# Attention scores per head in fp32, each head of a pair in its own half of TensorE's rows

## The diff under test

Each pair of heads now occupies 112 rows: the first head rows 0 to 47, the second rows 64 to 111; rows 48 to 63 are a gap. Each head's scores are one fp32 matmul over its own 48 rows, in every unit. The spread q, the high and low parts of q and k, and the instructions that made them are gone. The scores of a pair's two heads go to two banks, so a chunk's scores are complete in one slot. Outputs go one slot forward, and write another bank. The mask of a chunk is made in one slot. q, k and alpha come from the host with the gap filled in.

```diff
-R = 2 * D
+ODD = 64
+R = ODD + D
+HR = (slice(0, D), slice(ODD, R))
...
-        def score_bank(n, half):
-            return m.hps[1] if first(n) and half == 1 else bank[BSC]
+        def score_bank(n, two):
+            if two == 0:
+                return bank[BSC]
+            return m.hps[1] if first(n) else bank[BY]
+
+        def y_bank(n):
+            return bank[BY] if first(n) else bank[BSC]
...
 # ScalarE, side_one
-                if slot in (2, 5):
-                    spread_q(n, slot // 3 + 1)
-                if slot in (3, 6) and not in_fp32(n):
-                    round_k(n, slot // 3)
-                if slot in (3, 6, 9):
-                    copy_y(n, slot // 3 - 1, par)
-                if slot == 10 and more:
-                    spread_q(n + 1, 0)
+                if slot in (2, 5, 8):
+                    copy_y(n, slot // 3, par)
...
 # VectorE
-            def mask(n, c, half):
-                use = 2 * (UT * n + c) + half
-                dve.wait_ge(sc_summed, use + 1)
-                dve.tensor_tensor(probs[half][:, :, :], score_bank(n, half)[:, :].rearrange("p (h t) -> p h t", h=4),
-                                  causal[:, None, :].to_broadcast([P, 4, P]), ALU.mult).then_inc(sc_masked, 1)
+            def mask(n, c):
+                dve.wait_ge(sc_summed, UT * n + c + 1)
+                for two in range(2):
+                    dve.tensor_tensor(probs[two][:, :, :],
+                                      score_bank(n, two)[:, :].rearrange("p (h t) -> p h t", h=PAIRS),
+                                      causal[:, None, :].to_broadcast([P, PAIRS, P]), ALU.mult).then_inc(sc_masked, 1)
...
-                if slot in (3, 6) and not in_fp32(n):
-                    split_qk(n, slot // 3)
...
 # TensorE, scores
-                for h in range(2):
-                    to = score_bank(n, half)[:, h * 2 * P:(h + 1) * 2 * P]
-                    qs = [q[:, 2 * half + h, :, :].rearrange("p two t -> p (two t)")
-                          for q in ([q_whole[:, 0, :, :, :]] if in_fp32(n) else q_diag)]
-                    if in_fp32(n):
-                        op = pe.matmul(to, k_div[:, 2 * half + h, c, :], qs[0], start=True, stop=True)
-                    else:
-                        op = split_matmul(pe, to, [k[:, 2 * half + h, :] for k in k_part], qs, True, True)
+                for h in range(PAIRS):
+                    for two in range(2):
+                        op = pe.matmul(score_bank(n, two)[:, h * P:(h + 1) * P], k_div[HR[two], h, c, :],
+                                       q_mul[HR[two], h, c, :], start=True, stop=True)
                 op.then_inc(sc_summed, 1)
...
 # TensorE, outputs
+                pe.wait_ge(sc_masked, 2 * g + 2)
                 for h in range(PAIRS):
-                    if h % 2 == 0:
-                        pe.wait_ge(sc_masked, 2 * g + h // 2 + 1)
-                    y = bank[BY][:, h * 2 * D:(h + 1) * 2 * D]
+                    y = y_bank(n)[:, h * 2 * D:(h + 1) * 2 * D]
...
-                        op = pe.matmul(y, probs[h // 2][:, 2 * (h % 2) + two, :], v_pad[:, c, h, two, :],
+                        op = pe.matmul(y, probs[two][:, h, :], v_pad[:, c, h, two, :],
...
 # TensorE, side_one
-                    scores(n, c, 0)
+                    scores(n, c)
                 if slot in (2, 5, 8):
...
-                    scores(n, c, 1)
-                if slot in (3, 6, 9):
-                    outputs(n, c - 1, par)
+                    outputs(n, c, par)
...
 # TensorE, first unit
             for c in range(UT):
-                scores(0, c, 0)
+                scores(0, c)
                 if c > 0:
                     transpose_k(0, 0, c)
-                scores(0, c, 1)
                 increments(0, 0, c)
                 outputs(0, c, 0)
...
 # host
+    def channels_first(a, gap):
+        rows = np.full((B, PAIRS, R, S), gap, a.dtype)
+        for two in range(2):
+            rows[:, :, HR[two]] = a.transpose(0, 1, 3, 2)[:, two::2]
+        return rows
```

More of the change, by code:

```diff
@@ L246, in pipeline @@
             xn_one = sb1("xn_one", [P, UT, DM])
[L247 to L250, removed]
+            spare = sb1("spare", [R, 6, 512])
             v_pad = sb1("v_pad", [P, UT, PAIRS, 2, 2 * D])
@@ L271, in pipeline @@
             excess = xn_one[0:R, 0:2, :].bitcast(mybir.dt.bfloat16).rearrange("p a c -> p (a c)")
[L273 to L280, removed]
+            step_v, step_state, step_product, step_head = (
+                spare[:, i, 0:PAIRS * D].rearrange("p (h e) -> p h e", h=PAIRS) for i in range(4))
+            step_in = spare[:, 4, 0:3 * PAIRS].rearrange("p (i h) -> p i h", i=3)
+            step_out = spare[0:1, 5, 0:2 * PAIRS * D].rearrange("p (two h e) -> p two h e", two=2, h=PAIRS)
         u_front = sb("u_front", [P, UT, DM])
@@ L334, in pipeline @@
         k_ready = sem("k_ready")
-        q_diag_ready = sem("q_diag_ready")
-        k_rounded = sem("k_rounded")
-        qk_split = sem("qk_split")
         kT_summed = sem("kT_summed")
@@ L421, in in_fp32 @@
             return isinstance(n, int) and n < 2
-        def splits_before(n, c):
-            return UT * (n - 2) + c
-        def score_bank(n, half):
-            return m.hps[1] if first(n) and half == 1 else bank[BSC]
+        def score_bank(n, two):
[4 more added lines that the diff above has]
+            return bank[BY] if first(n) else bank[BSC]
         def xT_bank(u, k):
@@ L579, in _ @@
             pool.affine_select(out=head_rows[:, 1:2], in_=head_rows[:, 1:2], compare_op=ALU.is_ge, fill=0.0,
-                               base=-D, pattern=[[0, 1]], channel_multiplier=1).then_inc(head_rows_done, 1)
+                               base=-ODD, pattern=[[0, 1]], channel_multiplier=1).then_inc(head_rows_done, 1)
             pool.memset(v_pad[:, :, :, :, :], 0.0).then_inc(pads_filled, 1)
@@ L622, in token_by_token @@
                 pool.reg_mov(moves_due, 0)
+                step(pool.memset(step_v[32:ODD, :, :], 0.0))
                 def of_head(two):
@@ L639, in token_by_token @@
                             "p c h d -> (p c) h d")
-                        move(pool.dma_start(step_v[two * D:(two + 1) * D, :, :], v_row.to_broadcast([D, PAIRS, D])))
+                        move(pool.dma_start(step_v[HR[two], :, :], v_row.to_broadcast([D, PAIRS, D])))
                     def spread(i):
@@ L712, in _ @@
         def _(act):
[L714 to L729, removed]
             def clamp(n, c):
@@ L777, in copy_y @@
                     act.wait_ge(stored[par], 16 + 8 * (n - par))
-                act.activation(x[par][:, c, :], bank[BY][:, 0:DM], ACT.Copy).then_inc(x_ready, 1)
+                act.activation(x[par][:, c, :], y_bank(n)[:, 0:DM], ACT.Copy).then_inc(x_ready, 1)
             def high_xT(u, par, k, scale=1.0):
@@ L783, in high_xT, with side_one @@
                                scale=scale).then_inc(xT_high, 1)
-            def side_one(b, par, slot, more=True):
+            def side_one(b, par, slot):
                 n = 2 * b + par
@@ L790, in side_one @@
                     check_range(n, par)
-                if slot in (2, 5):
-                    spread_q(n, slot // 3 + 1)
-                if slot in (3, 6) and not in_fp32(n):
-                    round_k(n, slot // 3)
-                if slot in (3, 6, 9):
-                    copy_y(n, slot // 3 - 1, par)
-                if slot == 10 and more:
-                    spread_q(n + 1, 0)
+                if slot in (2, 5, 8):
+                    copy_y(n, slot // 3, par)
                 for k in TRANSPOSES_ONE.get(slot, ()):
                     high_xT(n, par, k, g_col[:, k:k + 1])
-                if slot == 11 and more:
-                    round_k(n + 1, 0)
             def fold_up(n, kind):
@@ L842, in _ @@
             act.activation(act_warm[:, :], limits[:, 0:1], ACT.Copy)
-            act.wait_ge(head_rows_done, 3)
-            spread_q(0, 0)
             copy_kT(0, 0, 0)
             clamp(0, 2)
-            spread_q(0, 1)
             check_range(0, 0, (0,))
@@ L851, in _ @@
             check_range(0, 0, (1,))
-            spread_q(0, 2)
             split.high(act, ONE_W[0])
@@ L869, in side_zero @@
             def side_zero(j):
-                if j == 1:
-                    spread_q(1, 0)
                 for slot in DELAYED.get(j, (j,)):
@@ L887, in _ @@
                 m.act_relu(act, NU - 2, j)
-                side_one(B - 1, 1, j, False)
+                side_one(B - 1, 1, j)
                 if j == 5:
@@ L995, in scale_q @@
                     dve.wait_ge(y_summed, UT * (n - 1) + c + 1)
-                    dve.wait_ge(q_diag_ready, UT * (n - 1) + c + 1)
                 dve.wait_ge(F_scanned, UT * n + c + 1)
@@ L1015, in prepare_k @@
                 scale_k(n, c)
-            def split_qk(n, c):
-                q = splits_before(n, c)
-                dve.wait_ge(q_diag_ready, UT * n + c + 1)
+            def mask(n, c):
```

(55 more changed lines are left out.)

## The computation

```python
# q, k, v, alpha: (B, H, S, D) = (4, 8, 768, 48)
for t in range(S):
    state = alpha[:, :, t, :, None] * state + np.einsum('bhd,bhe->bhde', k[:, :, t], v[:, :, t])
    y[:, :, t] = einsum('bhd,bhde->bhe', q[:, :, t], state)
x = y as (B, S, H * D)
xn = (x - mean) / sqrt(var + 1e-6) * g_ln
x = x + relu(xn @ w_ch1) @ w_ch2                 # 384 -> 1536 -> 384
u = x + real(fft(fft(x, axis=1), axis=2))        # then the same MLP with other weights
```

## Where the time went without the edit

| | before |
|---|---|
| median of runs | 795.99 us |
| profiled execution, own time | 795.89 us |
| its span | 794.4 us |
| granted TensorE clock, mean | 1.00 |
| TensorE busy (weight loads) | 99% (98%) |
| VectorE busy | 62% |
| ScalarE busy | 32% |
| GpSimd busy | 9% |
| chain that ended last | PE 94%, DVE 4% |

### One profiled run, no edit

How to read it: one execution, slowest core, us unless ns; L and a number is a source line. 1 busy time by engine, 2 the same in 40 slices (tenths; PEclk the granted TensorE clock), 3 DMA queues, 4 the chain that set the end, 5 groups by cost and what they waited for, 6 DMA issues and landing times.

```text
span 794.4 us, 13368 instructions
## 1 busy us (share of the span) xinstructions
PE 785.1 (99%) x5014; PEld 779.5 (98%) x5014; DVE 489.5 (62%) x1061; ACT 257.6 (32%) x480; POOL 72.8 (9%) x119
## 2 busy tenths in 40 slices
PE   7999999999999999999999999999999999999998
PEld 7899999999999999999999999999999999999998
DVE  7894876858858768588587775436543564342422
ACT  5672342233413423424234332212221222111211
POOL 2234000000000000000001300210012000300000
PEclk9999999999999999999999999999999999999999
DMA  8825231042122320422313511120002100000000
GB/s 179 179 81 133 58 90 31 31 90 51 29 70 59 87 71 31 109 77 75 130 48 109 193 66 51 45 100 31 1 31 72 59 0 8 22 0 31 1 31 30
DMA packets 60363, 51.37 MB, mean 65 GB/s; under 512 B 26524, under 2 KB 60060, under 8 KB 60316
## 3 DMA queue, kind: packets, MB, share of 16 engines
q1 hardware_dynamic: 60316, 50.74, 23.4%
HBM read 41.29 MB, written 13.37 MB: 69 GB/s over the span
## 4 chain that ended last, share of the span: by engine, by line
PE 94%; DVE 4%; issue 0%; DMA 0%; ACT 0%; POOL 0%; DVEq 0%
PE h L44 13%; PE h L46 12%; PE h L45 12%; PE acc L46 12%; PE acc L44 12%; PE acc L45 12%; PE side_bank L1401 5%; PE side_bank L44 3%; PE side_bank L45 3%; PE side_bank L46 3%; PE side_bank L1397 2%; PE side_bank L1409 2%; PE side_bank L1378 2%; PE side_bank L1363 1%; PE side_bank L1341 1%; DVE F_inv L986 1%
## 5 line engine op out<-in xcount | busy, mean ns | idle before, releaser
L121 DVE SCALAR_TENSOR_TENSOR hT_low<-h,hT_high 128x384 fp32r<-128x384 f32 x192 | 106.5, 555 | 169.2 <-ACT hT_high L116 168.1
L44 PE MATMUL h<-xnT_high,w_high 128*128 128x384 f32 x576 | 198.3, 344 | 0.5 <-DVE xnT_low L1073 0.3
L116 ACT ACTIVATE hT_high<-h 128x384 fp32r<-128x384 f32 x192 | 94.1, 490 | 314.0 <-PE h L46 313.5
L44 PE MATMUL acc<-w_high,hT_high 128*128 128x384 f32 x576 | 193.7, 336 | 0.0
L46 PE MATMUL h<-xnT_high,w_low 128*128 128x384 f32 x576 | 193.7, 336 | 0.0
L45 PE MATMUL h<-xnT_low,w_high 128*128 128x384 f32 x576 | 193.1, 335 | 0.0
L46 PE MATMUL acc<-w_high,hT_low 128*128 128x384 f32 x576 | 192.8, 335 | 0.0
L45 PE MATMUL acc<-w_low,hT_high 128*128 128x384 f32 x576 | 192.4, 334 | 0.0
L44 PEld LDWEIGHTS h<-xnT_high,w_high 128*128 128x128 f32 x576 | 108.5, 188 | 1.0 <-issue 0.5
L45 PEld LDWEIGHTS h<-xnT_low,w_high 128*128 128x128 f32 x576 | 108.5, 188 | 0.2
L45 PEld LDWEIGHTS acc<-w_low,hT_high 128*128 128x128 f32 x576 | 108.2, 188 | 0.0
(11 more groups left out here) (132 smaller groups left out, 955.0 us busy)
## 6 DMA issues: line engine op xcount, KB each, us to landing
stage<-w_dram SPq DMA_DIRECT2D x24, 384.0 KB, 3.3
x_scratch<-x_unit SPq DMA_DIRECT2D x8, 576.0 KB, 3.0
a_in<-alpha_dram SPq DMA_DIRECT2D x7, 576.0 KB, 5.5
q_in<-q_dram SPq DMA_DIRECT2D x7, 576.0 KB, 7.8
k_in<-k_dram SPq DMA_DIRECT2D x7, 576.0 KB, 8.5
v_pad<-v_dram SPq DMA_DIRECT2D x14, 288.0 KB, 4.9
xb<-x_scratch SPq DMA_DIRECT2D x4, 576.0 KB, 4.1
xb<-x_turned SPq DMA_DIRECT2D x4, 576.0 KB, 6.7
```

The lines of the kernel that those rows point to most:

```text
L44: pe.matmul(out, wh, xh, start=start, stop=False)
L116: act.activation(self.hT[0][:, j % H_SLOTS, :], self.hps[j % H_BANKS][:, 0:UN], ACT.Relu).then_inc(self.h_high, 1)
L121: dve.scalar_tensor_tensor(out=self.hT[1][:, j % H_SLOTS, :], in0=self.hps[j % H_BANKS][:, 0:UN], scalar=0.0, in1=self.hT[0][:, j % H_SLOT ...
```

## Expected

TensorE, busy 99% of the span, was taken as the bound, so only its issue time counts. With overlap, -15 + 3 + 6 + 0.5, given as about -5 us from 796, led to 791.5 us, range 785 to 806.

## Measured

New time over old: 1.021, so slower.

| | before | after |
|---|---|---|
| median of runs | 795.91 us (795.82 to 796.01, 4 runs) | 812.57 us (808.42 to 816.67, 4 runs) |
| ratio | | 1.021 (95%: 1.014 to 1.028) |
| profiled execution (its span) | 795.89 us (794.4) | 808.89 us (807.4) |
| TensorE busy | 785.1 us (99%) | 785.4 us (97%) |
| chain that ended last | PE 94% | PE 68%, "issue" 21% |

The four runs after fall in two levels, 808.4 and 808.9 us against 816.3 and 816.7 us; in the higher pair TensorE's mean granted clock was 0.983 instead of 0.996, so the median lies between two kinds of execution. The change is slower; whether by more than 2% the interval leaves open.

What follows compares the result with a forecast made beforehand.

Steps and rivals of the forecast that it cites:

- its terms, -15, +3, +6 and +0.5: Overlapping scores -15 us; wider increments and transposes of k +3; array mode changes +6; first unit's waits and loads +0.5.
- I expect no new wait: Later slots: masks come a slot ahead, so no new wait; only the first unit pays about 0.5 us.
- a chunk takes about 0.9 us: Scores after: if both row halves work at once, weight loads included, 24 chunks take 21.6 us, 15 us less.
- the 0.72 that the sum took from one row: Scores before: six matmuls of 256 columns start 0.72 us before the next stage, so twelve take 1.44 us a chunk.
- 36.6 us for all scores before: Scores before: 18 chunks at 1.44 us and six fp32 chunks at 1.78 us, together 36.6 us.
- gain of 15 us: All scores: from 36.6 us before to 21.6 us after, if the two row halves work at the same time.
- wider transposes and increments: k on 112 rows: 2.1 us more for 160 increment records, about 1 us for 80 transposes of k.
- term for changes between whole array and halves: Twice a chunk the array may run dry: 48 times an estimated 0.1 to 0.2 us, 5 to 9 us.
- rival that the prediction put on the other side: Scores: weight loads of the halves go one after another, 5.6 us more, about 805 us in total; slower given 0.36.

Runs made afterwards that it cites:

- version with both repairs: Changed kernel with 24 instead of 18 dummy matmuls at the start and the last chunk's outputs and copy back in slot 9: 794.24 us, ratio 0.9994.

## Afterwards

### Why the prediction was wrong

The forecast was 791.5 us in a range of 785 to 806, from a sum of about -5 us (its terms, -15, +3, +6 and +0.5, add up to -5.5); measured were 812.57 us, 16.7 us more than before.

The main cause is not in the arithmetic that the change is about: TensorE, busy 99% of the time before, now stood still in two places, the loop's back edge (6.9 us) and the units' ends (7.7 us). The sum had no term for the first, and for the second it said "I expect no new wait". Without both the kernel took 794.1 us at the full clock; with both it took 808.4 to 808.9 us, 12.7 us over before. A third loss, of clock, makes the two higher runs:

- Code fetch at the loop's back edge, the jump from its end to its start: 6.9 us. TensorE's loop grew from 1528 to 1563 instructions and began 96 instructions later. Entering its second pass, TensorE stood 2.17 and 2.85 us for nothing that the profile shows, with a packet of code just ahead of the first standstill, one at the start of the second and five later in that pass, and ran at half clock (granted 0.50) from 200.5 to about 207 us. With the slow stretch, the unit took 61.68 us instead of 54.27. With nothing but 24 more instructions (six dummy matmuls in idle time) ahead of the loop, the stall and the fetches vanished, and the time at full clock fell from 808.6 to 801.8 us. The kernel before, with its old attention and only padded to the changed kernel's instruction counts, got the stall: its unit around the back edge went from 53.3 to 59.3 us. The Trainium skill, Runtime: NRT & Kernel Launch, Instruction fetch mechanics, says that code is refilled in blocks of 256 instructions, that TensorE's buffer has room for 2048, and that a taken branch to a block outside the current window of two pages forces a fetch. The stalls agree with such a fetch. The window of two does not fit this case: the loop before is about six such blocks long, and its back edge brought no packet of code from 190 to 295 us. An estimate from the 256 of the Trainium skill: the second standstill came about nine instructions into the loop, and if a block begins there, the changed loop touches eight blocks, and both the loop before and the one shifted by 24 touch seven. That a loop of 1563 instructions was fetched again, shorter than the 2048 that the Trainium skill gives the buffer, is measured; that the eighth block decides is an estimate, and why it would is not known.
- Outputs one slot forward, 7.7 us. The prediction looked at the masks and said "I expect no new wait". That step failed. It did not follow the other end: the 2.6 us of outputs in slot 9 stood between VectorE's statistics and normalisation of the unit and the transposes in slot 11 that need them. Without them TensorE reached those transposes early and waited 0.43 us for xn_one and 0.24 us for hT_low in five of six such units (0.81 and 0.31 in the sixth). From start to start of the matmuls around them, the two waits cost 0.60 and 0.41 us, and the units took 54.0 and 54.4 us instead of the 53.2 and 53.3 of before. In the kernel with the 24 instructions more, putting the last chunk's outputs back brought the time at full clock from 801.8 to 794.1 us.
- The clock in the first unit, 8 us in half of the changed kernel's executions, none of the four of before. One of the longer executions of the kernel with the 24 instructions more showed the granted clock at half from 20 to 40 us. TensorE's work there is thinner than it was: 6.98 us busy in 10 to 20 us instead of 8.26, since scores are shorter and outputs wait for both masks. That this is why the clock fell is argued, not shown: the profiled execution of the changed kernel has the same 6.98 us and kept the full clock. The version with both repairs showed it in two of ten runs, and the kernel before never went below a mean of 0.997.

What was right: the row halves do work at the same time, weight loads included. The step "a chunk takes about 0.9 us" measured 1.09 us from start to start. Before, most groups of six score matmuls took 0.80 us and not the 0.72 that the sum took from one row, so a chunk took up to 1.60 us. By the prediction's own 36.6 us for all scores before, its gain of 15 us becomes 10.4 (24 times 1.09 is 26.2); with 0.80 us for 30 of the 36 groups it is an estimated 12.8. The wider transposes and increments cost what was reckoned (14 ns a record, 248 to 262 and 247 to 261). The term for changes between whole array and halves, 5 to 9 us, is shown only ahead of the scores: there an MLP group of nine matmuls took 1.66 us instead of 1.56, and the four transposes 0.48 us instead of 0.28, part of that for their 112 rows. The Trainium skill, TensorEngine Tiling, Tiling Modes, says that a change of mode drains the engine; these gaps agree. The MLP groups behind the scores took 1.70 us instead of 1.59, but behind the outputs, which use the whole array, they take 1.65 to 1.68 in both kernels: most of that comes with the fp32 work ahead of them, and not with the halves. Together these costs eat nearly all: two units took 106.51 us before and 105.97 us in the version with both repairs. What was left of the idea is 1.8 us of the 5 that the sum promised, and the change as made lost it to the two standstills.

The rival that the prediction put on the other side, weight loads of the halves one after another at 805 us, is not what happened: the time came out worse than it for other reasons.

### What to carry to other kernels

Where TensorE is busy 99% of the time, any instruction that moves has covered something: before moving 2.6 us of TensorE work out of a slot, read which engine's chain ran under it and by when its result is needed. And when a loop's body or anything ahead of it changes its instruction count, compare the code fetches (the instruction queue's packets by stretch) and the "issue" waits, those for nothing that the profile shows, where the loop jumps back, before judging the idea; here a shift of 24 instructions was worth more than the whole gain in arithmetic.

### What the runs showed of the hardware that I had not expected

- Two matmuls of 48 rows in different halves of the rows, writing different banks, start within 0.01 us of each other, fp32 weights included. Over a chunk that is 0.068 us a record (16 in 1.09 us), in place of the 0.11 us of the output matmuls beside them.
- A loop of 1563 TensorE instructions stalled 5.0 us at its back edge or not at all, depending on 24 instructions in front of it.
- The granted clock dropped to half at the start of the second of two standstills, of 2.17 and 2.85 us with three matmuls between them. In the kernel before with padded code, the granted clock was 1.00 in 209 to 212 us and 0.54 in 212 to 214 us, behind standstills of 1.77 and 2.07 us.
- fp32r matmuls of the MLP take about 0.1 us more for nine behind fp32 work than behind fp32r work (1.65 to 1.68 us behind outputs, 1.59 behind the old scores), whether the fp32 work uses the whole array or its halves.
- A semaphore increment alone in TensorE's stream costs about 0.12 us when nothing hides it: 96 of them held the first transposes of k back by 11.2 us. The 36 inside the loop lengthened no unit (53.33 and 53.18 us, as before).
